# Half of the last tile's scores in another slot, and a new order inside the slots of each engine

**Profiler page.** The page is one execution under the profiler, slowest core; times in us unless marked ns, Lnnn a source line. Parts: engine busy times, 40 slices in busy tenths (PEclk is TensorE's granted clock), DMA queues, the critical chain, the costliest instruction groups (busy, mean ns, idle before and its releaser), DMA issues.

```text
span 980.1 us, 13896 instructions
## 1 busy us (share of the span) xinstructions
PE 868.6 (89%) x4912; PEld 772.0 (79%) x4912; DVE 432.1 (44%) x1059; ACT 409.5 (42%) x901; POOL 309.0 (32%) x419
## 2 busy tenths in 40 slices
PE   5865778988788998888898899999999999999997
PEld 4654567777777887777887799999999999999996
DVE  3545656656566554666564423223223222222222
ACT  5545655455565454655532324332222222222222
POOL 5884365444563444644426414300000000000000
PEclk9988859999999998999999999999999999999999
DMA  6638223343333333433212204000000000000000
GB/s 186 174 103 220 83 83 93 93 104 99 102 101 92 86 87 105 116 88 97 56 57 74 87 1 129 1 33 1 1 33 1 33 1 1 33 1 1 33 1 32
DMA packets 42724, 66.60 MB, mean 68 GB/s; under 512 B 8032, under 2 KB 20320, under 8 KB 42656
## 3 DMA queue, kind: packets, MB, share of 16 engines
q1 hardware_dynamic: 42656, 65.71, 24.3%
HBM read 60.90 MB, written 4.79 MB: 67 GB/s over the span
## 4 chain that ended last, share of the span: by engine, by line
PE 74%; DVE 8%; issue 6%; ACT 6%; POOL 4%; DMA 1%; SPq 1%; ACTq 0%; DVEq 0%; POOLq 0%
PE psum L737 10%; PE psum L766 7%; PE psum L788 7%; PE psum L786 7%; PE psum L787 7%; PE psum L804 7%; PE psum L805 7%; PE psum L803 7%; PE psum L707 5%; PE psum L682 3%; PE psum L663 3%; PE psum L668 2%; DVE es L944 2%; ACT es L1099 2%; PE psum L750 1%
## 5 line engine op out<-in xcount | busy, mean ns | idle before, releaser
L1011 DVE SCALAR_TENSOR_TENSOR act<-act,psum 128x384 f32<-128x384 f32 x96 | 53.2, 554 | 288.8 <-ACT act L1155 288.8
L1155 ACT ACTIVATE act<-psum,three 128x384 f32<-128x384 f32 x96 | 55.7, 580 | 289.1 <-PE psum L788 289.1
L663 PE MATMUL psum<-qk_hi 128*128 128x128 f32 (+2 forms) x192 | 70.0, 370 | 70.0 <-issue 29.4
L1057 ACT ACTIVATE prob<-prob,nmax 128x128 f32<-128x128 f32 (+4 forms) x144 | 83.6, 581 | 113.1 <-DVE nmax L875 112.9
L786 PE MATMUL psum<-x_hi,w_hi 128*128 128x384 f32 x384 | 130.0, 339 | 0.0
L788 PE MATMUL psum<-x_hi,w_lo 128*128 128x384 f32 x384 | 130.0, 339 | 0.0
L787 PE MATMUL psum<-x_lo,w_hi 128*128 128x384 f32 x384 | 129.5, 337 | 0.0
L805 PE MATMUL psum<-w_hi,g_lo 128*128 128x512 f32 x288 | 113.9, 395 | 0.0
L804 PE MATMUL psum<-w_lo,g_hi 128*128 128x512 f32 x288 | 113.7, 395 | 0.0
L803 PE MATMUL psum<-w_hi,g_hi 128*128 128x512 f32 x288 | 112.0, 389 | 0.0
L547 POOL TENSOR_TENSOR qk_hi<-qk_raw,qk_hi 64x256 fp32r<-64x256 f32 (+1 forms) x64 | 55.9, 873 | 169.2 <-ACT qk_hi L1049 167.7
(11 more groups left out here) (92 smaller groups left out, 1931.4 us busy)
## 6 DMA issues: line engine op xcount, KB each, us to landing
qk_raw<-qk SPq DMA_DIRECT2D x64, 240.0 KB, 4.3
qk_raw<-qk SPq DMA_DIRECT2D x64, 128.0 KB, 2.8
bias<-cum_dram SPq DMA_DIRECT2D x32, 256.0 KB, 3.5
bias_tail<-cum_dram SPq DMA_DIRECT2D x32, 144.0 KB, 4.1
out<-out_sb SPq DMA_DIRECT2D x6, 768.0 KB, 3.5
bias<-cum_dram SPq DMA_DIRECT2D x32, 128.0 KB, 3.2
v_raw<-v_main SPq DMA_DIRECT2D x32, 128.0 KB, 2.2
w_raw<-w_in SPq DMA_DIRECT2D x16, 256.0 KB, 3.2
```

Of the source, the lines that this page charges most:

```text
L663: pe.matmul(ps, q, qk_hi[p][:, keys], start=(e_ == heads[0]), stop=False)
L1057: sc.activation(p, p, ACT.Exp, scale=-1.0, bias=nmax[:, u % 2, col:col + 1], accum_out=rsum[:, u % 2, col:col + 1]).then_inc(exp_done, 1)
```

**Old kernel.**

| what | value |
|---|---|
| time, median of 2 runs | 982.3 us (980.97 to 983.62) |
| the profiled execution's own time | 981.87 us |
| its span | 980.1 us |
| granted TensorE clock, mean | 0.956 of full speed |
| TensorE busy | 868.6 us, 89% |
| TensorE weight loads | 772.0 us, 79% |
| VectorE busy | 432.1 us, 44% |
| ScalarE busy | 409.5 us, 42% |
| GpSimd busy | 309.0 us, 32% |
| read and written in the chip's memory | 60.90 and 4.79 MB |

**Task.**

```python
def _attn_ref(q, k, v, s):                       # (4, 8, 576, 64), s (4, 8, 576)
    scores = (1 / sqrt(D)) * q @ k.T
    cum = cumsum(maximum(s, 0))
    bias = -(cum[:, :, :, None] - cum[:, :, None, :])
    scores = where(causal, -1e9, scores + minimum(bias, 0.0))
    attn = exp(scores - max(scores)); attn /= sum(attn) + 1e-9
    return attn @ v

def _moe_ref(x, w_in, w_out, g_ln):              # 512 -> 1024 -> 512
    h = x @ w_in
    e = exp(h - max(h)); solu = h * e / (sum(e) + 1e-9)
    ln = (solu - mean(solu)) / sqrt(var(solu) + 1e-6) * g_ln
    return ln @ w_out

def _moe2_ref(x, w_in, w_out):                   # 512 -> 2048 -> 512
    h = x @ w_in
    return (h * clip(h + 3, 0, 6) / 6) @ w_out
```

**Change tried.** The scores of the fifth tile (k = 4) are computed in two parts, one per head, in two slots; the banks of the other tiles of a second-kind unit change with it. Queries and keys are stored twice by the host and come with one transfer instead of two, and they are loaded and split in other slots. The values are padded by the host, so they too come with one transfer. On VectorE, ScalarE, GpSimd and TensorE the operations of a slot are put in another order. `scores_ready` and the other semaphores count as before; `tail_half_ready` is new.

```diff
@@ -61,7 +61,7 @@
     TILES_BEFORE.append(TILES_BEFORE[-1] + len(_tiles))
     LOS_BEFORE.append(LOS_BEFORE[-1] + (2 if _tiles[0][0] == NQ - 1 else 1))
 
-S_BANKS = [((2 * (u % PAIRS) + k) % 3,) if FIRST_KIND[u] else ((0,), (1,), (2,), (0,), (1, 2))[k] for u, k in ITEM]
+S_BANKS = [((2 * (u % PAIRS) + k) % 3,) if FIRST_KIND[u] else ((0,), (1,), (0,), (0,), (1, 2))[k] for u, k in ITEM]
 S_BEFORE = [max([m for m in range(n) if set(S_BANKS[m]) & set(S_BANKS[n])], default=-1) for n in range(ITEMS)]
 TAIL_AT = 2 * BANK - 288
 
...
@@ -142,8 +142,8 @@
 
 SPLIT_AT = {}
 for _u in range(UNITS):
-    SPLIT_AT.setdefault(BASE[_u] - 3, []).append((_u, 0))
-    SPLIT_AT.setdefault(BASE[_u] - (2 if FIRST_KIND[_u] and _u % (2 * PAIRS) else 1 if _u else 2), []).append((_u, 1))
+    SPLIT_AT.setdefault(BASE[_u] - (3 if _u % (2 * PAIRS) <= PAIRS else 4), []).append((_u, 0))
+    SPLIT_AT.setdefault(BASE[_u] - 2, []).append((_u, 1))
 
 VALUES_SLOT = {}
 VALUES_AT = {}
...
@@ -151,7 +151,6 @@
     for _e in range(2):
         VALUES_SLOT[_u, _e] = BASE[_u] + (1 + _e if not FIRST_KIND[_u] else _e)
         VALUES_AT.setdefault(VALUES_SLOT[_u, _e], []).append((_u, _e))
-X_AT = {STARTS[t] - 2: t for t in range(NT)}
 
 
 def units_before(t):
...
@@ -160,7 +159,16 @@
     return 2 * PAIRS * b + (PAIRS if q < CUT else 2 * PAIRS)
 
 
-def build(nc, qk0, qk1, v_main, v_tail, s, w_in, w_out, g_ln, w2_in, w2_out, cum_dram, out):
+def whole_at(t):
+
+    return scales_slot(units_before(t) - 1)
+
+
+X_AT = {max(STARTS[t] - 3, whole_at(t)): t for t in range(NT)}
+SPLIT_X_AT = {n + 1: t for n, t in X_AT.items()}
+
+
+def build(nc, qk0, qk1, v_rows, s, w_in, w_out, g_ln, w2_in, w2_out, cum_dram, out):
     with ExitStack() as ctx:
         def sem(name):
             return ctx.enter_context(nc.semaphore(name))
...
@@ -421,11 +430,12 @@
                 if load >= 3:
 
                     u_, e_ = (load - 3) // 2, (load - 3) % 2
-                    sp.wait_ge(scores_ready, BASE[u_] + (e_ if FIRST_KIND[u_] else 4) + 1)
+                    if FIRST_KIND[u_] or e_ == 1:
+                        sp.wait_ge(scores_ready, BASE[u_] + (e_ if FIRST_KIND[u_] else 4) + 1)
+                    else:
+                        sp.wait_ge(tail_half_ready, sum(not k for k in FIRST_KIND[:u_ + 1]))
                 w = QW[c] + KN[c]
-                src = (qk1, qk0)[c][head_of(u, e)]
-                for half in (slice(0, DH), slice(DH, P)):
-                    sp.dma_start(qk_raw[p][half, 0:w], src).then_inc(qk_loaded[p], 16)
+                sp.dma_start(qk_raw[p][:, 0:w], (qk1, qk0)[c][head_of(u, e)]).then_inc(qk_loaded[p], 16)
 
             def load_bias(u, e):
                 before = user_before(u)
...
@@ -475,6 +483,10 @@
             load_bias_tail(first_tail)
             for n in range(-2, BASE[UNITS] + 4):
 
+                for load in range(3, 2 * UNITS):
+                    u_, e_ = (load - 3) // 2, (load - 3) % 2
+                    if BASE[u_] + (e_ if FIRST_KIND[u_] else 2 * e_ + 2) == n + 2:
+                        load_qk(load // 2, load % 2)
                 for u in range(2, UNITS):
                     for e in range(2):
                         before = user_before(u)
...
@@ -485,10 +497,6 @@
                         before = max(m for m in range(u) if not FIRST_KIND[m])
                         if BASE[before] + 4 == n + 1:
                             load_bias_tail(u)
-                for load in range(3, 2 * UNITS):
-                    u_, e_ = (load - 3) // 2, (load - 3) % 2
-                    if BASE[u_] + (e_ if FIRST_KIND[u_] else 4) == n + 2:
-                        load_qk(load // 2, load % 2)
                 for u in range(2, UNITS):
                     for e in range(2):
                         if VALUES_SLOT[user_before(u), e] == n:
...
@@ -609,15 +617,15 @@
             w_in_next = 0
             for n in range(-3, END + 1):
                 t, r = STEP_AT.get(n, (None, None))
-                if n + 1 in STARTS[:NT]:
-                    behind = split_x(STARTS.index(n + 1))
-                if r == 5:
-                    behind = variance(t)
+                if n in SPLIT_X_AT:
+                    behind = split_x(SPLIT_X_AT[n])
                 for u in range(UNITS):
-                    if BASE[u + 1] == n:
+                    if BASE[u + 1] + 1 == n:
                         behind = widen(u)
                 for u, e in VALUES_AT.get(n, ()):
                     behind = split_v(u, e)
+                if r == 5:
+                    behind = variance(t)
                 for u, e in SPLIT_AT.get(n, ()):
                     behind = split_qk(u, e, behind)
                 for _ in range(1 if n < 8 else 2):
...
@@ -635,38 +643,35 @@
 
         @block.tensor
         def _(pe):
-            def scores(n):
+            def scores(n, part=None):
+
                 u, k = ITEM[n]
                 c = kind(u)
-                last_load = load_of(u, 1 if k == 4 else TILES[n][0][1])
+                last_load = load_of(u, part if k == 4 else TILES[n][0][1])
                 pe.wait_ge(q_lo_done, last_load + 1)
                 pe.wait_ge(k_lo_done, last_load + 1)
-                if S_BEFORE[n] >= 0:
+                if part != 1 and S_BEFORE[n] >= 0:
                     pe.wait_ge(max_done, TILES_BEFORE[S_BEFORE[n] + 1])
-                    if ITEM[S_BEFORE[n]][1] == 4:
-
-                        pe.wait_ge(pT_lo_done, LOS_BEFORE[S_BEFORE[n] + 1])
-                    elif 2 in S_BANKS[n] and any(ITEM[m][1] == 4 for m in range(max(0, n - 5), n)):
-                        m = max(m for m in range(n) if ITEM[m][1] == 4)
-                        pe.wait_ge(pT_lo_done, LOS_BEFORE[m + 1])
+                if part != 1 and 2 in S_BANKS[n]:
+
+                    m = max([m for m in range(n) if ITEM[m][1] == 4], default=-1)
+                    wait(pe, pT_lo_done, LOS_BEFORE[m + 1])
                 for tile, e, _ in TILES[n]:
                     at, w = scores_of(n, tile), KW[tile]
                     q_at = (tile if c else tile - 2) * P
                     diag0 = tile * P
-                    heads = (0, 1) if e is None else (e,)
+                    p = load_of(u, part if e is None else e) % 3
+                    q = qk_hi[p][:, q_at:q_at + P]
                     for lo_, hi_ in [(0, w)] if w <= BANK else [(0, w // 2), (w // 2, w)]:
                         ps = psum[:, at + lo_:at + hi_]
-                        for e_ in heads:
-                            p = load_of(u, e_) % 3
-                            q = qk_hi[p][:, q_at:q_at + P]
-                            keys = slice(QW[c] + lo_, QW[c] + hi_)
-                            pe.matmul(ps, q, qk_hi[p][:, keys], start=(e_ == heads[0]), stop=False)
-                            if hi_ > diag0 and e_ == heads[0]:
-                                mask = mask_tail if e is None else mask_bf
-                                pe.matmul(psum[:, at + diag0:at + hi_], ident_bf[:, :], mask[:, 0:hi_ - diag0],
-                                          start=False, stop=False)
-                            last = pe.matmul(ps, q, qk_lo[p][:, keys], start=False, stop=(e_ == heads[-1]))
-                last.then_inc(scores_ready, 1)
+                        keys = slice(QW[c] + lo_, QW[c] + hi_)
+                        pe.matmul(ps, q, qk_hi[p][:, keys], start=(part != 1), stop=False)
+                        if hi_ > diag0 and part != 1:
+                            mask = mask_tail if e is None else mask_bf
+                            pe.matmul(psum[:, at + diag0:at + hi_], ident_bf[:, :], mask[:, 0:hi_ - diag0],
+                                      start=False, stop=False)
+                        last = pe.matmul(ps, q, qk_lo[p][:, keys], start=False, stop=(part != 0))
+                last.then_inc(tail_half_ready if part == 0 else scores_ready, 1)
 
             def transpose_probs(n):
                 pe.wait_ge(exp_done, TILES_BEFORE[n + 1])
...
@@ -807,15 +812,15 @@
 
             pe.wait_ge(consts_done, 4)
             pe.wait_ge(mask_tail_done, 2)
-            pe.wait_ge(zeros_done, 3)
+            pe.wait_ge(zeros_done, 1)
             for n in range(-2, END):
                 t, r = STEP_AT.get(n, (None, None))
+                if 0 <= n < ITEMS:
+                    transpose_probs(n)
                 if n in SCALES_AT:
                     scales(SCALES_AT[n])
                 for u, e in SUMS_AT.get(n, ()):
                     weighted_values(u, e)
-                if 0 <= n < ITEMS:
-                    transpose_probs(n)
                 if r in (1, 2) and t >= 1:
                     transpose_ln(t - 1, r - 1)
                 if r in (0, 1, 2):
...
@@ -824,7 +829,13 @@
                     q = 2 * (t - 2) + (r - 3) // 2
                     project(q, (0, 16, 8)[r - 3], (8, 24, 16)[r - 3])
                 if 0 <= n + 2 < ITEMS:
-                    scores(n + 2)
+                    k = ITEM[n + 2][1]
+                    if k == 4:
```

(77 more changed lines are left out.)

**After the run.** New time over old: 0.9442, so faster.

| | before | after |
|---|---|---|
| time, median of 2 runs | 982.3 us (980.97 to 983.62) | 927.45 us (927.4 to 927.5) |
| ratio, 95% interval | | 0.9442 (0.9387 to 0.9496) |
| the profiled execution's own time, its span | 981.87, 980.1 us | 927.4, 925.6 us |
| granted TensorE clock, mean | 0.956 | 0.972 |
| TensorE busy / not busy | 868.6 / 111.5 us | 846.5 / 79.1 us |

The kernel is 54.9 us faster. The second MLP runs to the end as before: the distance from its first matmul to the end of the span is 423.1 us before (980.1 - 557.0) and 421.6 us after. 53.0 us of the gain are there by its first matmul, and 52.4 us by the last transpose of attention, so all but some 1.5 us lies in the slots shared by attention and the first MLP.

A forecast was written before the change was run, and what follows sets the result against it. TensorE was taken to bound the kernel, with only its idle time winnable: 14 + 12 + 10 + 6 = 42 us, about a third returning as new waits, leaving 28 us, so 954 us; range 928 to 978 us, 8 times in 10.

The forecast's parts named there:

- TensorE's busy time: TensorE, whole kernel: no matmul is taken away, so only its idle time can be won.
- The earlier splits of queries and keys: Scores wait 18.0 us for split queries and keys; earlier loads and splits save about 10 us.
- TensorE's new order: In shared slots, the probabilities' transposes lose the cover of the values' matmuls; one of the new waits, not sized singly.
- a third comes back: Of the 42 us, about a third returns as new waits: row maxima, uncovered transposes, longer softmax and norm chain; leaves 28.
- Its five waits: TensorE's waits in the slots shared by attention and first MLP: 77.7 us of its idle time.
- issue: TensorE's 27.0 us booked as issue, read as partly row maxima held behind MLP operations; 6 us counted as gain.
- Same-slot row maxima: Rival, bank 0: TensorE stops 32 times, 0.69 + 0.82 us, costing 48 us; ends at 1,000 us; slower by over 2%: 0.10.
- The softmax and norm chain: First MLP's chain of softmax and layer norm is stretched over one more slot; a new wait, not sized singly.
- terms for p_lo: Scores wait 12.3 us for the fifth tile's p_lo; with bank-2-only wait and halves nearly all goes, 12 us.
- The copy for `project`: TensorE waits 20.4 us for VectorE's last copy in its slot; moved behind the probabilities' split, about 14 us should go.

The follow-up runs named there:

- One engine's old order among two new ones: Kernel before with the new order on TensorE and VectorE, ScalarE and GpSimd in their old order: 1019.5 us, ratio 1.0373.

**Why the gain was twice what was predicted.**

The direction was right: 954 us were predicted, with 28 us to win, and 927.45 us came, with 54.9. Three steps of the prediction failed. TensorE's busy time was taken as fixed, and 22.1 us of it went. The earlier splits of queries and keys were sized at 10 us, and taken out of the kernel after they are worth 25.2 us. TensorE's new order was put down as a cost, and is worth 25.9 us there. The last two are prices of the whole kernel and hold busy time too, so the three are not a sum.

**The main cause of the outcome.** Attention and the first MLP run as a pipeline of slots over five engines that each work in order, and the slot's length was set by several waits in parallel, each behind a different engine. The change takes them away together. Measured one by one: the new order inside the slots is worth 28.6 us on the kernel before (953.6 us) and 30.5 us in the kernel after (957.9 us without it). Splitting queries and keys into high and low parts one slot earlier (the second head in 19 of 32 units, the first head in 12) is worth 25.2 us in the kernel after (952.7 us without it). The halves, that is the last tile's scores in two parts with the relaxed wait for p_lo (the low part of the transposed probabilities, made by VectorE), let that gain through: 11.0 us in the kernel after. Earlier loads give 5.4 us, which is not clear of noise, the single transfers nothing (ratio 0.9997). Put into the kernel after or taken out, parts share gains, so these numbers are not a sum; the clean cut is orders 28.6 us and all else 24.3 us.

**TensorE's busy time, put at nothing, fell by 22.1 us.** The prediction said that what can be won is TensorE's idle time: 42 us of its waits, of which a third comes back. Its five waits fell by more, from 77.7 to 24.2 us, but about 21 us (53.5 less 32.4, an estimate) came back elsewhere, 11.7 of them ahead of the transposes, for exponentials (1.5 to 13.2 us). So the time in which TensorE is not busy fell by 32.4 us, from 111.5 to 79.1, near the 28 forecast, with both sides of the sum too small: that this net comes close is luck. The rest of the 54.5 us of span, 22.1 us, is busy time for the same 4,912 matmuls (868.6 to 846.5 us). Single parts show the same. With the splits in their old slots the span is 27.0 us longer than after, 16.0 us of it not busy and 11.0 us busy; with TensorE's old order it is 27.8 us, 20.7 and 7.1. A wait here cost more than its own length.

**Splits, taken as 10 us, are 25.2 us.** The prediction read 18.0 us of waits booked under GpSimd's splits, and separately 27.0 us booked as "issue", time without a releaser in the view, which it took in part for row maxima held up by MLP operations and of which it counted 6 us. The timeline shows that such an issue wait ends when GpSimd finishes the low part of the keys (266.26 us, scores at 266.36 us), and so do 18 waits that make 26.9 of the 27.0 us. The runs agree: on the kernel before the earlier split slots alone brought issue and splits from 45.0 to 10.2 us, and with only these slots put back in the kernel after, the issue wait returned to 28.4 us and the waits for splits to 14.6 us. So 45 us, not 18, stood at the splits, and after the change 11.8 us are left of them.

**TensorE's new order was put down as a cost, and is worth 25.9 us.** The prediction said that transposing the probabilities ahead of the values' matmuls loses cover and gives back part of the gain. Without this order the kernel after takes 953.4 us. The transposes do wait 13.2 us for exponentials, but with TensorE's old order they wait 12.3 us too, so the lost cover is about 1 us of it; with the splits in their old slots this wait is 5.1 us, so it is mostly the earlier splits that lay it bare. What the old order costs stands mostly elsewhere: the scales (matmuls with the factors that normalise a unit's result) at the head of TensorE's slot wait 21.5 us for the sums of the values' parts, 6.4 us with the new order. VectorE, in its own new order, adds these sums behind p_lo, which needs ScalarE's copy of the transposed probabilities (VectorE waits 69.0 us for it from 150 to 440 us, 59.0 with TensorE's new order). The transposes feed this chain, and with the old order they come last in it.

**The new waits that it feared were small.** Same-slot row maxima between scores in one bank were the prediction's way to be slower, 48 us for 32 of them. With the halves alone the kernel took 979.6 us, no more than before and 4.0 us more than with the relaxed wait alone (975.6 us), and TensorE waits 0.4 us for a row maximum behind scores in the kernel after. The softmax and norm chain, which the change stretches by a slot, has no run of its own. Moving the MLP's exponential and square behind the attention's exponentials in ScalarE's slot gives 926.9 us, the same.

**The terms for p_lo and for the copy did not hold as prices.** p_lo was taken as 12 us, the length of its wait. With this wait alone relaxed, it went to zero and the kernel gained 6.5 us; the waits for the copy, and for splits with issue, had each grown by 4 us. The copy for `project` was taken as 14 us, as VectorE did it last in its slot; that holds for one of the two copies of a tile, the other stood first. Its wait fell by 8.0 us, and in the run with VectorE's and ScalarE's order alone it fell by 11 us (20.4 to 9.1) while the time stayed at 982.3 us and the scales' wait for sums grew from 4.4 to 17.5 us. A wait removed singly is filled by others.

**What the sum could not show is that parts need one another.** Halves alone 2.6 us, split slots alone 7.3 us, both 19.6 us: with the splits early, the same scores wait 29.6 us for p_lo instead of 12.3. The surplus is clear of noise only narrowly (1 to 12 us, an estimate from the intervals). Whether the two parts of the scores are needed for it, or the relaxed wait alone would do, no run shows. TensorE's order alone is 0.3 to 0.9% slower, VectorE's and ScalarE's alone change nothing (1.0007), and these three together gain 24.7 us: in the first ScalarE still waits 75.3 us for row maxima from 150 to 440 us, in the second its wait for transposes grows from 51.0 to 94.2 us. A sum of waits, whatever is discounted from it, has no term for this.

**The clock.** The mean granted clock is 0.972 for 0.956, and from 250 to 350 us it is 1.00 for 0.93. The prediction named no gain from it. By the means alone 868.6 us of busy time would become 854.3 us (an estimate), so up to 14.3 of the 22.1 us may be the clock's. A higher mean clock does not bring the gain by itself: executions at 0.971 took 982.9 us with VectorE's and ScalarE's order alone, 958.2 us with TensorE's added, and 927.5 us for the kernel after. Whether the clock is a cause or only follows is open for its share of the busy time. In the ramp, extra matmuls that raised it from 0.82 to 0.94 left the kernel at 930.4 us, but they were busy 27.3 us themselves, so that run shows only that this way of raising it does not pay.

**What to carry to other kernels.**

In a pipeline of engines that each work in order, list for every engine what it waits for in one slot and change the order on all engines of the loop together: half of a reordering can be worth nothing or cost 4%. Before sizing a wait that the profile books as "issue", look in the timeline at what ended just ahead of it. And price a wait by what takes its place when it goes, which only a run without that wait shows: here 12.3 us of wait gave 6.5 us. Ask too what becomes of the busy time: 22.1 of the 54.5 us won here were not idle before.

**What the runs showed of the hardware.**

Extra matmuls can raise the granted clock without a gain: from 30 to 150 us it went from 0.82 to 0.94 with 101.45 instead of 91.18 us of TensorE busy, 27.3 us of them the extra matmuls', and the time did not fall (930.4 against 927.45 us). The same 4,912 matmuls were busy 868.6 us before and 846.5 us after, so TensorE's busy time is no constant of a kernel. TensorE's waits booked as "issue" ended, in all 18 cases of 0.3 us or more, about 0.1 us behind the GpSimd operation that its scores needed. Merging two transfers of 64 partitions into one of 128 changed nothing (0.9997, 0.9979 to 1.0016) at a DMA share of 24%. One engine's old order among two new ones cost 37 us, more than any single part of the change gains.
